# Routing logits out of attention's weighted sums instead of out of a stage of transposes and products

### What is the reference?

```python
def _attn_ref(q, k, v, n_sink, window):      # q, k, v: (2, 8, 768, 64), n_sink 4, window 128
    ...
    a = a / (np.sum(a, axis=-1, keepdims=True) + 1e-09)
    return np.matmul(a, v).astype(np.float32)

def _moe_ref(x, w_skip, w_gate, w1, w2):     # x: (1536, 512), E = 8, F = 1024
    do_compute = x @ w_skip > 0
    logits = x[do_compute] @ w_gate
    e_idx = np.argmax(logits, axis=1)
    ...                                      # gate = softmax probability of e_idx
    y[mask] = gate_w[mask, None] * (np.maximum(xc[mask] @ w1[e], 0.0) @ w2[e])
    ...                                      # tokens with a skip score of 0 or less pass through

def _moe2_ref(x, w_in, w_out, a, b):         # d_ff = 2048
    h = x @ w_in
    ...                                      # g = P(h) / Q(h), elementwise
    return (g @ w_out).astype(np.float32)
```

### What does the change do?

Each value row of a head grows from 66 to 74 columns: 64 values, the one, and 9 products of that row with the head's part of the routing weights. TensorE makes these products once per group, from a transposed copy of the values (`v_turned`, laid out on the host, 768 KB more per group), two heads at a time: 14 products with 18 columns each per group, issued in the group's third step. ScalarE copies them into the value rows. The weighted sums then carry each head's share of the logits; VectorE multiplies them with the inverse of the denominator and adds four heads up in each step (two more instructions). Routing begins with one addition of the two halves; its 48 transposes, 48 products and 12 evacuations are gone. The splits of `w2` move behind that: on ScalarE behind the exponential, on VectorE to the end of routing's chain. Twelve filler matmuls are added ahead of the counting, and six more behind it.

```diff
-    VW = z.DH + 2
+    L = z.E + 1
+    VW = z.DH + 1 + L
+    PAIRS = G // 2
...
                 sp.dma_start(v_sink[g][:, :, 0:z.DH], v_first[b, g]).then_inc(v_loaded[g], 16)
-            sp.dma_start(keep.w_route[:, :, 0:z.E + 1], w_route.rearrange("(k p) c -> p k c", p=P)).then_inc(keep.w_route_loaded, 16)
+                if n == 0:
+                    sp.dma_start(w_pairs[:], w_route.rearrange("k p c -> p k c")).then_inc(w_pairs_loaded, 16)
+                else:
+                    sp.wait_ge(shared, n)
+                sp.dma_start(vT[:], v_turned[b, g]).then_inc(vT_loaded[g], 16)
+                sp.dma_start(v_firstT[:], v_first_turned[b, g]).then_inc(vT_loaded[g], 16)
...
+            def share(n):
+                b, g = n // 2, n % 2
+                if n == 0:
+                    pe.wait_ge(w_pairs_loaded, 16)
+                else:
+                    pe.wait_ge(v_shares_ready, 2 * n)
+                    pe.wait_ge(sink_evac, n * SINK_TILES)
+                pe.wait_ge(vT_loaded[g], 32 * (b + 1))
+                for pair in range(PAIRS):
+                    w = w_pairs[:, g * PAIRS + pair, :]
+                    heads = slice(2 * pair, 2 * pair + 2)
+                    for i in range(z.QT):
+                        pe.matmul(v_shares_ps[:, i, heads], vT[:, pair, i * P:(i + 1) * P], w, start=True, stop=True)
+                    mm = pe.matmul(sink_shares_ps[:, heads], v_firstT[:, pair, :], w, start=True, stop=True)
+                mm.then_inc(shared, 1)
...
             def weigh(j):
...
                     pe.wait_ge(v_loaded[g], 32 * (b + 1))
+                    pe.wait_ge(v_shares_ready, 2 * (n + 1))
...
                 if j < STEPS:
                     score(j)
+                    n, i = place(j)
+                    if i == 2:
+                        share(n)
                 if j >= LAG_O:
                     weigh(j - LAG_O)
...
+            def keep_shares(n):
+                g = n % 2
+                act.wait_ge(shared, n + 1)
...
+                act.activation(v_sb[g][:, :, :, z.DH + 1:], v_shares_ps, ACT.Copy).then_inc(v_shares_ready, 1)
+                act.activation(v_sink[g][:, :, z.DH + 1:], sink_shares_ps, ACT.Copy).then_inc(v_shares_ready, 1)
...
                 nc.vector.reciprocal(row_inv[:], row_den[:]).then_inc(inv_ready, 1)
                 dve.wait_ge(inv_ready, j + 1)
+                if j >= 2:
+                    dve.wait_ge(shares_summed, j - 1)
+                nc.vector.tensor_tensor(shares[j % 2][:], sums_ps[:, :, z.DH + 1:], row_inv[:].unsqueeze(2).to_broadcast([P, G, L]),
+                                        ALU.mult).then_inc(shares_ready, 1)
...
+                dve.wait_ge(shares_ready, j + 1)
+                nc.vector.tensor_reduce(keep.logit_parts[:, g, b * z.QT + i, :], shares[j % 2][:].rearrange("p h c -> p c h"), AX_X, ALU.add).then_inc(shares_summed, 1)
...
 def routing(nc, z, keep, w1, w2, rows_dram):
-    WARM_COUNT, WARM_GATHER = 12, 12
+    WARM_MEMBER, WARM_COUNT, WARM_GATHER = 12, 18, 12
...
-            for t in range(T + 1):
-                if t < T:
-                    transpose(t)
-                if t >= 1:
-                    score(t - 1)
+            keep_warm(pe, keep, warm_ps[:], WARM_MEMBER)
             pe.wait_ge(member_ready, 1)
...
         def _(act):
-            for t in range(T):
-                act.wait_ge(xT_done, t + 1)
-                if t >= 2:
-                    act.wait_ge(scored, t - 1)
-                act.activation(xT[t % 2][:], xT_ps[t % 2][:], ACT.Copy).then_inc(xT_copied, 1)
-                if t >= T - W2_SPLITS - 2 and t < T - 2:
-                    split_w2_high(nc, z, keep, 0, (t - (T - W2_SPLITS - 2),))
             act.wait_ge(below_ready, 1)
             act.activation(weights[:], below[:], ACT.Exp).then_inc(exped, 1)
+            split_w2_high(nc, z, keep, 0)
...
-            split_w2_low(nc, z, keep, 0)
             dve.wait_ge(iotas, 7)
-            dve.wait_ge(scored, T)
-            step(nc.vector.tensor_copy(logits[:], logits_ps[:, :, 0:E + 1]))
+            step(nc.vector.tensor_tensor(logits[:], keep.logit_parts[:, 0], keep.logit_parts[:, 1], ALU.add))
...
             step(nc.vector.tensor_copy(keep.tile_begin[:, E:], tile_end[:, E - 1:]))
+            split_w2_low(nc, z, keep, 0)
```

More of the change, by code:

```diff
@@ L44, in __init__, with attention @@
         assert self.N <= self.NOWHERE
-def attention(nc, z, keep, q, k, v, v_first, w_route, coef, rows_dram, mixed_dram, n_sink, window):
+def attention(nc, z, keep, q, k, v, v_first, v_turned, v_first_turned, w_route, coef, rows_dram, mixed_dram, n_sink, window):
     G = z.H // 2
     GC = G * z.DH
-    VW = z.DH + 2
+    L = z.E + 1
+    VW = z.DH + 1 + L
+    PAIRS = G // 2
     SCALE = 1.0 / float(z.DH) ** 0.5
@@ L77, in attention @@
         v_sink = [sb(f"v_sink{g}", [G * n_sink, G, VW]) for g in range(2)]
+        vT = sb("vT", [P, PAIRS, z.S])
+        v_firstT = sb("v_firstT", [P, PAIRS, G * n_sink])
+        w_pairs = sb("w_pairs", [P, 2 * PAIRS, 2 * L])
+        shares = [sb(f"shares{i}", [P, G, L]) for i in range(2)]
         mask = sb("mask", [P, 3, 2 * P])
@@ L99, in attention @@
         sink_probsT_ps = sink_ps[0:G * n_sink, 0:P]
+        shares_end = P + z.QT * G * L
+        v_shares_ps = sink_ps[:, P:shares_end].rearrange("p (i h c) -> p i h c", i=z.QT, h=G)
+        sink_shares_ps = sink_ps[0:G * n_sink, shares_end:shares_end + G * L].rearrange("p (h c) -> p h c", h=G)
+        assert shares_end + G * L <= 512 and G % 2 == 0 and 2 * z.DH == P
         assert sink_cols + G * VW <= 512
@@ L130, in attention @@
         normed = sem("normed")
+        w_pairs_loaded = sem("w_pairs_loaded")
+        vT_loaded = [sem(f"vT_loaded{g}") for g in range(2)]
+        shared = sem("shared")
+        v_shares_ready = sem("v_shares_ready")
+        shares_ready = sem("shares_ready")
+        shares_summed = sem("shares_summed")
         def place(j):
@@ L167, in _ @@
                 if n == 0:
-                    sp.wait_ge(zeroed, 7)
+                    sp.wait_ge(zeroed, 4)
                     sp.wait_ge(sink_ones, 4)
@@ L202, in _ @@
                 pool.memset(v_sink[g][:], 0.0).then_inc(zeroed, 1)
-                pool.memset(v_sb[g][:, :, :, z.DH + 1:], 0.0).then_inc(zeroed, 1)
                 pool.memset(v_sb[g][:, :, :, z.DH:z.DH + 1], 1.0).then_inc(zeroed, 1)
@@ L212, in _ @@
                 ones = v_sink[g][:, :, z.DH]
-                pool.wait_ge(zeroed, 6)
+                pool.wait_ge(zeroed, 4)
                 pool.wait_ge(ones_ready, 1)
@@ L219, in _ @@
                                    pattern=[[n_sink, G]], channel_multiplier=-1).then_inc(sink_ones, 1)
-            pool.memset(keep.w_route[:], 0.0).then_inc(zeroed, 1)
             pool.wait_ge(masks_cleared, 2)
@@ L372, in sink_keys @@
                                ACT.Copy, scale=SCALE).then_inc(k_sink_ready, 1)
+            def keep_shares(n):
+                g = n % 2
+                act.wait_ge(shared, n + 1)
+                if n == 0:
+                    act.wait_ge(zeroed, 4)
+                elif n >= 2:
+                    act.wait_ge(summed, (n - 1) * z.QT)
+                act.activation(v_sb[g][:, :, :, z.DH + 1:], v_shares_ps, ACT.Copy).then_inc(v_shares_ready, 1)
+                act.activation(v_sink[g][:, :, z.DH + 1:], sink_shares_ps, ACT.Copy).then_inc(v_shares_ready, 1)
             def evacuate(j):
@@ L410, in _ @@
                     exponentials(j - 1)
+                if j < STEPS:
+                    n, i = place(j)
+                    if i == 2:
+                        keep_shares(n)
+                if 0 <= j - 1 < STEPS:
                     n, i = place(j - 1)
@@ L525, in routing @@
         sem = lambda name: ctx.enter_context(nc.semaphore(name))
-        xT = [sb(f"route_xT{i}", [P, z.KD, P]) for i in range(2)]
         logits = sb("logits", [P, T, E + 1])
@@ L568, in routing @@
         assert z.N <= 2 ** 11
-        xT_ps = [ps(f"route_xT_ps{i}", [P, z.KD, P]) for i in range(2)]
-        logits_ps = ps("logits_ps", [P, T, P])
+        warm_ps = ps("warm_ps", [P, P])
         rank_ps = ps("rank_ps", [P, E, T])
@@ L577, in routing @@
         iotas = sem("iotas")
-        xT_done = sem("route_xT_done")
-        xT_copied = sem("route_xT_copied")
-        scored = sem("route_scored")
         chain = sem("route_chain")
@@ L631, in _ @@
         def _(pe):
-            def transpose(t):
-                if t >= 2:
[L635 to L646, removed]
-            for t in range(T + 1):
-                if t < T:
-                    transpose(t)
-                if t >= 1:
-                    score(t - 1)
+            keep_warm(pe, keep, warm_ps[:], WARM_MEMBER)
             pe.wait_ge(member_ready, 1)
@@ L656, in _ @@
             pe.matmul(totals_ps[:], keep.ones[:], member[:], start=True, stop=True).then_inc(counted, 1)
-            keep_warm(pe, keep, xT_ps[0][:, 0, :], WARM_COUNT)
+            keep_warm(pe, keep, warm_ps[:], WARM_COUNT)
```

(37 more changed lines are left out.)

### What did one profiled run look like?

One profiled execution on the slowest core, in us unless ns is written; L12 is line 12 of the kernel. 1 busy time (PEld: TensorE's weight loads), 2 busy tenths in 40 slices (PEclk: granted clock), 3 DMA queues, 4 the chain that ended last, 5 costly groups with the idle time before them and its releaser, 6 DMA issues. The chain is left out here.

```text
span 575.7 us, 9048 instructions
## 1 busy us (share of the span) xinstructions
PE 540.8 (94%) x3162; PEld 469.0 (81%) x3163; DVE 399.8 (69%) x428; ACT 316.9 (55%) x558; POOL 274.4 (48%) x230
## 2 busy tenths in 40 slices
PE   7799999989579999999869999999999999999997
PEld 7798999878578999999757888888888888888885
DVE  5768786613714446656616999898889888888885
ACT  6668776726004244454416776756656565755653
POOL 7746453000221111100006999866666767667672
PEclk9899999989979999999979999999999999999999
DMA  9945371049725669999240122101100000100001
GB/s 286 319 166 159 119 237 41 2 153 372 279 66 203 240 217 388 394 395 388 75 155 24 55 60 68 56 0 52 41 19 0 1 1 1 73 1 0 1 1 73
DMA packets 41255, 74.59 MB, mean 130 GB/s; under 512 B 15727, under 2 KB 15727, under 8 KB 41216
## 3 DMA queue, kind: packets, MB, share of 16 engines
q1 hardware_dynamic: 38048, 65.11, 32.5%
q10 hardware_dynamic: 1728, 5.24, 2.7%
q0 software_dynamic: 1440, 3.73, 2.1%
HBM read 63.26 MB, written 11.80 MB: 130 GB/s over the span
## 5 line engine op out<-in xcount | busy, mean ns | idle before, releaser
L1488 DVE RECIPROCAL den<-den 128x512 f32<-128x512 f32 x48 | 160.9, 3352 | 31.6 <-POOL den L1290 31.5
L1290 POOL TENSOR_TENSOR den<-den,side 128x512 f32<-128x512 f32 x47 | 61.1, 1300 | 73.4 <-ACT den L1414 73.4
L1341 PE MATMUL moe_h_ps<-x_hi,work 128*128 128x512 f32 x376 | 94.2, 392 | 0.2 <-ACT x_hi L1395 0.2
L1341 PEld LDWEIGHTS moe_h_ps<-x_hi,work 128*128 128x128 f32 x376 | 70.5, 188 | 16.8 <-ACT x_hi L1395 0.4
L936 PEld LDWEIGHTS h_ps<-x_tok,w_sb 128*128 128x128 f32 x576 | 67.8, 197 | 3.9 <-issue 3.3
L936 PE MATMUL h_ps<-x_tok,w_sb 128*128 128x128 f32 x576 | 68.2, 281 | 2.5 <-issue 1.4
L1292 POOL TENSOR_TENSOR g<-g,square 128x512 f32<-128x512 f32 x48 | 62.6, 1304 | 5.1 <-ACT g L1419 5.1
L1408 ACT ACTIVATE square<-moe_h_ps 128x512 f32<-128x512 f32 x47 | 28.1, 597 | 61.2 <-PE moe_h_ps L1341 61.2
L1282 POOL TENSOR_TENSOR g_lo<-g,g_hi 128x512 fp32r<-128x512 f32 x47 | 61.0, 1298 | 0.1
L1360 PE MATMUL o_ps<-w_out_hi,g_hi 128*128 128x512 f32 x144 | 57.9, 402 | 0.3 <-ACT g_hi L1436 0.3
L1361 PE MATMUL o_ps<-w_out_lo,g_hi 128*128 128x512 f32 x144 | 56.7, 394 | 0.0
(11 more groups left out here) (192 smaller groups left out, 1033.3 us busy)
## 6 DMA issues: line engine op xcount, KB each, us to landing
w_raw<-in_w SPq DMA_DIRECT2D x32, 512.0 KB, 7.8
w_sb<-in_w SPq DMA_DIRECT2D x8, 2048.0 KB, 12.0
k_raw<-in_k SPq DMA_DIRECT2D x12, 512.0 KB, 3.9
q_raw<-in_q SPq DMA_DIRECT2D x12, 512.0 KB, 4.4
x_tok<-in_w_in ACTq DMA_DIRECT2D x8, 512.0 KB, 6.7
v_sb<-in_v SPq DMA_DIRECT2D x4, 768.0 KB, 6.5
rows_dram<-x_tok SPq DMA_DIRECT2D x2, 1536.0 KB, 6.0
mixed_dram<-x_tok SPq DMA_DIRECT2D x2, 1536.0 KB, 10.8
```

Source lines behind the costliest of these rows:

```text
L1290: pool.tensor_tensor(den[d][:], den[d][:], side[c % 2][:], ALU.add).then_inc(den_ready, 1)
L1341: mm = pe.matmul(bank(n), w[:, k, f], x[:, k, :], start=part == 0 and k == 0, stop=part == len(parts) - 1 and k == z.KD - 1)
L1488: nc.vector.reciprocal(den[d][:], den[d][:]).then_inc(inv_ready, 1)
```

### What were the times without the change?

| | |
|---|---|
| median of 3 runs | 581.22 us (577.28 to 581.29) |
| profiled execution | 577.43 us, span 575.7 us |
| PE, DVE, ACT, POOL busy | 94%, 69%, 55%, 48% of the span |
| attention | from the start to about 124 us |
| routing | from 124.1 us to about 158 us |
| experts, first instruction on VectorE | 161.9 us |
| mean granted TensorE clock | 0.979 |

### Faster or slower?

The kernel now needs 1.2% more time.

The changed kernel takes 587.22 us (585.02 to 589.03, four runs) against 579.25 us before (four runs together with it): ratio 1.0125, 95% interval 1.0086 to 1.0164. Its profiled execution has a span of 585.1 us, 9.4 us more than the 575.7 us before.

| | before | changed | longer by |
|---|---|---|---|
| second group starts | 33.89 | 39.52 | 5.6 |
| second group | 26.27 | 32.35 | 6.1 |
| third group | 26.09 | 35.10 | 9.0 |
| fourth group, to routing's start | 37.8 | 43.0 | 5.2 |
| routing starts (attention's length) | 124.08 | 149.99 | 25.9 |

What follows compares the result with a forecast made beforehand. TensorE was taken to bound attention, and a serial chain of transposes, products and small VectorE instructions to bound routing. Attention +16 us and routing -14 us gave +2 us on 581.2, say 583 us, range 574 to 592.

Steps and rivals of the forecast that it cites:

- within 1%: Whole kernel: the case that its time stays within 1% of the time before, chance 0.54.
- slower by over 1%: Whole kernel: the case that it gets slower by more than 1%, chance 0.26.
- TensorE bounds attention, so new matmuls there are paid in full: Attention: new products cost their weight loads, 14 x 2 records x 0.113 = 3.2 us per group, 12.7 us for four.
- The sum for attention, about +16 us: Attention: 12.7 us for new products, about 1 for the wide sink product, some 2 for a stall: about +16 us.
- Wider rows, copies and VectorE's additions fit in: Attention: wider value rows nearly free; ScalarE's copies and two VectorE instructions fit into idle time.
- A stall of some 2 us at the start: Attention's start: 768 KB more ahead of the next group's k, and products needing them, stall TensorE some 2 us.
- Routing gives back 14 us, not 19.4: Routing: gather moves 19.4 us forward, but SyncE's loads behind w2's low parts last until near 20 us: about -14 us.
- the last step: From routing's end to the experts' first instruction: stays at 3.8 us.

### Why was the prediction right on routing and on the products, and missed the clock?

The prediction was 583 us (574 to 592), a sum of about 16 us lost in attention and 14 us won in routing, with "within 1%" as the likeliest. Measured were 587.22 us, 1.25% slower: inside the range, and in the case "slower by over 1%", which had a chance of 0.26. That it is inside is owed to the width of the range, since a cost of some 9 us in attention had no term in the sum.

**The main cause of the measured outcome** is the length of attention, which grew by 25.9 us (from 124.1 to 150.0), more than the 15.4 us that the way through routing lost. Some 13 us of it are the new products' own time on a TensorE that was already the bound. Another 9.4 us are a loss of clock that goes with the products' few columns: a group's 14 products are 28 records with only 18 columns behind each weight load, and in the second half of such a burst or up to 2 us behind it TensorE's granted clock fell from 1.00 to 0.50 (1.2 instead of 2.4 GHz) and stayed there for 3 to 14 us, in the last three groups without any idle time of the engine; the 16 records of the weighted sums behind the third burst took 3.69 instead of 2.01 us. Padding the same products to 128 columns, their order and place in PSUM aside with nothing else of the computation changed, brought attention's end from 150.0 to 140.6 us (one profiled execution of each; 8.0 of these 9.4 us lie in the second and third group) and the kernel from 587.22 to 578.30 us (ratio to before 1.0125 and 0.9969). Put alone into the kernel before, without anything else of the change, the four bursts of 28 records moved attention's end by 24.5 us with 18 columns (in an execution of 603.15 us; the four runs took 593 to 605) and by 10.6 us with 128 columns.

**Step by step.**

- *TensorE bounds attention, so new matmuls there are paid in full.* Right. With 128 columns behind each load the products cost 3.2 us per group in the kernel before, as put down (14 products, two records each, 0.113 us per record). The two rows from which that price was read give 0.116 and 0.133 us by plain division (1.86 us for 16 loads, 0.53 for four); 0.113 comes out of the second once its last load's own 0.19 us is taken off, and it is the price that was measured.
- *The sum for attention, about +16 us.* The step that failed: it priced each record by its weight load alone and took the full clock for everything else. With 128 columns it came close: the padded kernel's attention is 140.6 - 124.1 = 16.5 us longer, of which 1.3 us are a fall of the clock of its own in attention's last weighted sums (3.35 instead of 2.01 us), and its experts begin 2.7 us later than before, for a forecast of 2. The measured 25.9 are these 16.5 and 9.4 of clock. The row of four sink products with 8 columns, from which the price was read, shows them between wide matmuls, at the full clock; it says what a record costs, and not what many of them do to the clock.
- *Wider rows, copies and VectorE's additions fit in.* Right: with one product instead of fourteen in the last three groups, these three groups were only 1.7 us longer than before, everything else of the change being in them; the three products left account for 0.9 of it.
- *A stall of some 2 us at the start.* TensorE waited 2.4 us for the transposed values, and VectorE 5.4 us instead of 1.4 for the next group's k. The second group began 5.6 us later in all; less the 3.2 us of the products at the full clock that leaves 2.4, about what was put down, but a clock at 0.50 for 6.8 us is in it, against 3.4 us in the kernel before. With the same code up to there it began 7.0 us later in another run, so the size of this step is known to some 1.5 us only.
- *Routing gives back 14 us, not 19.4, because SyncE's loads behind the low parts of `w2` end the stage near 20 us.* Right. The gather moved 18.6 us forward within the stage, but SyncE was through 20.7 us in. The experts' first VectorE instruction came 22.4 us after the stage's start, instead of 37.8: 15.4 us won. The difference from 14 is the last step, which took 1.7 us and not 3.8.

The two together give +10.5 us at the experts' start; 9.4 us of it are left at the end. Where the last 1.1 us come back was not traced.

**On the clock.** The clock went to 0.50 in stretches where TensorE shows 4.00 of 4.00 us busy. The Trainium skill, page "TensorE: Matmul & The Clock Gate", section "What's actually happening", says that the gate is set by how busy TensorE has been recently. By that rule alone a TensorE that is busy throughout, as the profile counts it, would have kept its clock here, and attention would have been 16.5 us longer instead of 25.9; the two kernels that differ only in the columns of the burst show that the profile's busy time doesn't tell what the gate goes by. The same page of the Trainium skill, section "HAM oscillation — how this bites in real kernels", explains a clock lost again and again by waits for a DMA between groups of matmuls. This trace shows falls of another kind: in the last three groups no wait stood before the fall, and the clock fell all the same.

**What stays open.** The few columns are one cause of a fall, not the only one: in both kernels with 128 columns (the padded one, and the kernel before with four wide bursts) the clock fell once more, in attention's last weighted sums, far behind the last burst and with TensorE busy (16 records in 3.34 and 3.35 us instead of 2.00 and 2.01). No run tells why. Spreading the 14 products between score matmuls and weighted sums did not keep the clock up (590.89 us, ratio 1.0173). So it is not enough that wide matmuls lie between them; sparser arrangements and widths between 18 and 128 were not tried. How long the clock stays low varied from group to group (about 3 us behind the fourth, 14 at the third burst) and between executions (593 to 605 us with the narrow burst alone), and no run tells why.

### What carries over to other kernels?

A matmul whose time is its weight load costs nearly the same with few columns as with many, but a run of those with few can take the clock from all that follows: read the granted clock and the time of a known neighbour (here the 16 records of the weighted sums) before and behind it. If the loads can't be saved, fill their columns: zeros that the next product overwrites cost 0.2 us per group here, and the kernel came out 9 us faster. And when a serial stage is cut short, look for the next thing that ends it, here the loads that wait for a transfer that had been hidden before.

### What was not expected of the hardware?

- Granted clock 0.50 without any idle time of TensorE: 28 records of 128 x 18 in a row (3.2 us at the full clock; 3.6 us on the values and 4.28 us on the identity where the clock fell within them), then 16 records of 128 x 66 in 3.68 us instead of 2.00.
- 128 instead of 18 columns behind each weight load of float32 took hardly more time: 3.3 us instead of 3.2 for 28 records on the identity, 3.4 instead of 3.2 on the values, and the clock stayed at 1.00 behind them.
- Granted clock 0.50 once more in both kernels with 128 columns, at the end of attention, with TensorE busy and the last burst 24 us back.
